# Layer one's last 1280 tokens moved into the block-product program of layer two

## The edit

Layer one keeps its old program for the first 1024 tokens only. Its last 1280 tokens are two blocks of 640 that run in layer two's program: seven block products of 320 columns for each step, layer one's weights streamed for each block, relu and square (`square_of`) on VectorE, and scale and offset (`affine`) on ScalarE. There, `down` keeps the hidden slice of the weights stationary for 512 of the 640 tokens, so the result comes out with features on the partitions, and handles the last 128 tokens as layer two does; `turn` transposes these 128 afterwards. The program has 40 steps (16 and 24) where it had 24. Attention units are moved: the tiles of the last tokens are 128, 512 and 128 wide, the two of 128 are one unit for all heads (`WIDE`), and the last batch's keys and values are worked in steps 0 to 4 (`late_unit`). The second-layer weights `O` have two buffers instead of three.

```diff
@@ -29,20 +28,22 @@
     NP = H // PAIR
     J = 6
     SP = S // J
-    FULL = N // TILE
-    LAST = N - FULL * TILE
-    TILES = FULL + 1
+    SRC = (0, TILE, 1024, 1536, 1664, 2176)
+    WIDTH = (TILE, TILE, TILE, P, TILE, P)
+    TILES = 2
+    FIRST = FC * TILES
     STEPS = FC // NP
     NG = 4
     GF = FC // NG
...
-    CH = SUPER // P
+
+    BLOCKS = ((0, 1024, 320), (0, 1664, 320), (1, 0, 384), (1, 768, 384), (1, 1536, 384))
+    NB = len(BLOCKS)
+    HALF_MAX = 384
...
-        cbuf, _ = place("cbuf", [P, 4, HALF_T], F32, xhi_at[0])
+        x_home = ((chunk(16), chunk(0)), (weights + 107 * DM * 2, g_at))
+        w_home = ((xhi_at[0], chunk(32)), (chunk(9), xhi_at[1]))
+        o_home = (chunk(36), chunk(28))
+        X_hi = [place(f"X{i}_hi", [P, 7, 2, HALF_MAX], F32R, x_home[i][0])[0] for i in range(2)]
...
+        ORDER = ((4, 0, 1, 2, 3), (3, 4, 5, 0, 1, 2))
+        order = lambda k: ORDER[BLOCKS[k][0]]
+        z_count = lambda k: sum(len(order(i)) for i in range(k))
+        act_count = lambda k: sum((len(order(i)) + 1) // 2 for i in range(k))
...
 
+        START = {1: (1, 0), 4: (1, 1), 7: (1, 2), 10: (1, 3), 13: (2, 0), 16: (2, 1), 19: (2, 2), 22: (2, 3)}
+        EXTRA = {17: (4, 0), 20: (3, 0), 23: (4, 1), 24: (4, 2), 26: (4, 3), 27: (5, 0)}
+        WIDE = (3, 5)
+        Q_ORDER = [(0, p) for p in range(NP)] + [at for _, at in sorted((START | EXTRA).items())]
...
+                here = xy[:, 0:NP, self.src:self.src + P] if self.wide else xy[:, p, self.src:self.src + self.w]
+                self.q = xy[:, p, start:start + TILE] if first else here if self.own else qbuf[:, 0:self.w]
                 self.v = (g_flat[0:SP, p, 0:PAIR * J * D].rearrange("s (h j e) -> s h j e", h=PAIR, j=J) if first else
...
+
+            return Unit(4, n) if 0 <= n < NP else None
...
+                   {3: ("B11", "T1"), 4: ("T2", "B22"), 5: ("T3", "B21"), 6: ("T4",)})
+        LATE_X = ({5: ("T1", "T3"), 6: ("T2", "T4")},
+                  {6: ("B11", "T1", "T2", "B22"), 7: ("T3", "B21", "T4")},
+                  {6: ("B11", "T1"), 7: ("T2", "B22", "T3", "B21", "T4")})
...
-                else:
-                    sp.wait_ge(down_done, n - 2 - (n - 3) // NJ)
+                    sp.wait_ge(h_ready, FIRST)
+                elif (n - 2) % NJ == NJ - 1:
+                    sp.wait_ge(z_ready, z_count((n - 2) // NJ + 1))
+                else:
+                    sp.wait_ge(down_done, n - 1 - (n - 2) // NJ)
...
+            def relu21(n):
+                act.wait_ge(bank_a_done, 4 * n + 4)
+                if n:
+                    act.wait_ge(G_ready, 4 * n)
+                nc.scalar.activation(h_half(n, "C21"), bank_a(n), ACT.Relu).then_inc(bank_a_taken, 1)
+
+            def affine(n, name):
+                act.wait_ge(squared[name], n + 1)
+                nc.scalar.activation(h_half(n, name), h_half(n, name), ACT.Identity, scale=s_col[:],
+                                     bias=b_col[:]).then_inc(affine_done[name], 1)
+
...
+            def stage_turn(k):
+                act.wait_ge(z_ready, z_count(k) + 1)
+                nc.scalar.activation(qbuf[:], Z[4], ACT.Copy).then_inc(turn_ready, 1)
...
+            def square_of(n, name):
+                if name == "C21":
+                    dve.wait_ge(bank_a_taken, 4 * n + 4)
+                else:
+                    dve.wait_ge({"C12": c12_done, "C22": c22_done, "C11": c11_done}[name], n + 1)
+                h = h_half(n, name)
+                nc.vector.scalar_tensor_tensor(h, h, 0.0, h, ALU.max, ALU.mult).then_inc(squared[name], 1)
 
...
+            def turn(k):
+                pe.wait_ge(turn_ready, k + 1)
+                for i in range(KC):
+                    last = nc.tensor.transpose(Z[4][:, i * P:(i + 1) * P], qbuf[:, i * P:(i + 1) * P], ident[:])
+                last.then_inc(turned, 1)
...
+                    for m in range(XPASS):
+                        if layer(n) or i == 4:
+                            cols = slice(i * P, (i + 1) * P)
+                            a, w = ((0, hi), (0, lo), (1, hi))[m]
+                            last = nc.tensor.matmul(Z[i], g2[:, f, a, cols], w[:, f, :], start=(j == 0 and f == 0 and m == 0),
+                                                    stop=(j == NJ - 1 and f == 1 and m == XPASS - 1))
+                        else:
+                            a, w = ((0, hi), (1, hi), (0, lo))[m]
+                            last = nc.tensor.matmul(Z[i], w[:, f, i * P:(i + 1) * P], g2[:, f, a, 0:TILE],
+                                                    start=(j == 0 and f == 0 and m == 0),
+                                                    stop=(j == NJ - 1 and f == 1 and m == XPASS - 1))
...
             product(0, "P2")
             for n in range(1, NSTEP):
                 product(n, "P1")
-                down(n - 1, 3)
+                down(n - 1, 0)
+                if late_unit(n - 1):
+                    kv_product(late_unit(n - 1))
                 product(n, "P5")
                 product(n, "P6")
-                down(n - 1, 4)
+                down(n - 1, 1)
                 product(n, "P3")
-                down(n - 1, 5)
+                down(n - 1, 2)
+                if n in (NJ, 2 * NJ):
+                    turn(n // NJ - 1)
+                if late_unit(n - 1):
+                    x_product(late_unit(n - 1))
+                if n == NP + 1:
+                    x_product(Unit(5, 0))
                 product(n, "P7")
-                down(n - 1, 0)
+                down(n - 1, 3)
                 product(n, "P2")
                 product(n, "P4")
-                down(n - 1, 1)
-                down(n - 1, 2)
-            for i in ORDER:
-                down(NSTEP - 1, i)
+                for q in range(4, len(order((n - 1) // NJ))):
+                    down(n - 1, q)
```

More of the change, by code:

```diff
@@ L168, in x_high, with layer @@
[L168 to L172, removed]
-            return xy[:, 2 * (i % 2):2 * (i % 2) + 2, at:at + 2 * P]
[L175 to L178, removed]
+        def layer(n):
+            return BLOCKS[n // NJ][0]
@@ new lines, in half_of, with x_half, x_raw, x_low @@
+        def half_of(n):
+            return BLOCKS[n // NJ][2]
+        def x_half(tensor, k, name):
+            rows, half = B_PART[name]
+            _, at, w = BLOCKS[k]
+            return tensor[:, 2 * rows:2 * rows + 2, at + w * half:at + w * (half + 1)]
+        def x_raw(k, name):
+            return T_raw[k % 2][:, T_UNIT[name], :, 0:BLOCKS[k][2]] if name in T_UNIT else x_half(xy, k, name)
+        def x_low(k, name):
+            return T_lo[k % 2][:, T_UNIT[name], :, 0:BLOCKS[k][2]] if name in T_UNIT else x_half(xlo, k, name)
@@ new lines, in x_high, with staged @@
+        def x_high(k, name):
+            return X_hi[k % 2][:, X_UNIT[name], :, 0:BLOCKS[k][2]]
+        ORDER = ((4, 0, 1, 2, 3), (3, 4, 5, 0, 1, 2))
+        order = lambda k: ORDER[BLOCKS[k][0]]
+        z_count = lambda k: sum(len(order(i)) for i in range(k))
+        act_count = lambda k: sum((len(order(i)) + 1) // 2 for i in range(k))
+        dve_count = lambda k: sum(len(order(i)) // 2 for i in range(k))
+        def staged(k, i):
+            l, at, _ = BLOCKS[k]
+            if l == 0:
+                return xy[:, 0:KC, at + TILE:at + TILE + P] if i == 4 else xy[:, i, at:at + TILE]
+            at += 2 * P * (i // 2)
+            return xy[:, 2 * (i % 2):2 * (i % 2) + 2, at:at + 2 * P]
@@ L286, in linear_attention_moe_kernel @@
         ha_taken, sq_done, ghi_done = sem("ha_taken"), sem("sq_done"), sem("ghi_done")
[L288 removed]
+        W_in, O_in = [sem(f"W{i}_in") for i in range(2)], [sem(f"O{i}_in") for i in range(2)]
         S_done = sem("S_done")
@@ L346, in load_q @@
                 if not n.fresh:
-                    sp.wait_ge(qT_done, n.u)
+                    sp.wait_ge(qT_done, Unit(*Q_ORDER[[i for i in range(n.qi) if Q_ORDER[i] in START.values()][-1]]).qi + 1)
                 for b, r0, r1, s0, s1 in n.parts:
@@ L687, in G_high, with gate @@
+            def gate(n, name):
+                (mish if layer(n) else affine)(n, name)
             def G_high(n, name):
-                if name == "C21":
+                if layer(n) == 0:
+                    act.wait_ge(affine_done[name], n + 1)
+                elif name == "C21":
                     act.wait_ge(bank_a_taken, 4 * n + 4)
                 else:
-                    act.wait_ge(mish_done, 3 * n + ("C12", "C22", "C11").index(name) + 1)
-                nc.scalar.activation(g_half(n, name, 0), h_half(name), ACT.Copy).then_inc(G_hi_done, 1)
@@ L708, in _ @@
                     W_high(n + 1, 1)
-                if leave:
-                    take_z(st - 1, 3)
-                mish(n, "C12")
+                if leave and BLOCKS[k - 1][0] == 0:
+                    stage_turn(k - 1)
+                elif leave:
+                    take_z(k - 1, 0)
+                gate(n, "C12")
                 G_high(n, "C12")
                 take_p(n, "P7")
```

(70 more changed lines are left out.)

583 lines of the change are left out of this document (333 added, 250 removed).

## What the kernel has to compute

```python
q_s = softmax(q over head_dim);  k_s = softmax(k over tokens)     # shifted by the max, + 1e-9 in the sum
x = q_s @ (k_s^T @ v)                                             # per head, then heads side by side
h = x @ w_in;   r = np.maximum(h, 0.0);  g = s * (r * r) + b;   x = g @ w_out        # layer one
h = x @ w_in2;  g = h * np.tanh(log(1 + exp(h)));               return g @ w_out2    # layer two
```

## Where the time went without the edit

| | |
|---|---|
| time, median of 3 runs | 831.98 us (831.96 to 832.44) |
| profiled execution, its time | 831.71 us |
| profiled execution, its span | 829.9 us |
| TensorE busy | 820.8 us, 99% of the span, 4366 matmuls |
| VectorE busy | 441.4 us, 53% |
| ScalarE busy | 389.0 us, 47% |
| GpSimd busy | 114.2 us, 14% |
| DMA | 53.13 MB, mean 64 GB/s |
| chain that ended last | TensorE 97% of the span |

### Its profile

How to read it: one execution, slowest core, us unless ns; L and a number is a source line. 1 busy time by engine, 2 the same in 40 slices (tenths; PEclk the granted TensorE clock), 3 DMA queues, 4 the chain that set the end, 5 groups by cost and what they waited for, 6 DMA issues and landing times.

```text
span 829.9 us, 10832 instructions
## 1 busy us (share of the span) xinstructions
PE 820.8 (99%) x4366; PEld 708.6 (85%) x4366; DVE 441.4 (53%) x653; ACT 389.0 (47%) x656; POOL 114.2 (14%) x127
## 2 busy tenths in 40 slices
PE   7999999999999999999999999999999999999998
PEld 5788888888888889998888889899899899898896
DVE  6887656553454545542537555545555545445432
ACT  6654434332333333443235665655566655555552
POOL 5100000000000000010001131221131231131210
PEclk9999999999999999999999999999999999999999
DMA  9912201111110101000010311312411322411202
GB/s 264 345 46 54 57 16 38 42 42 36 36 36 19 31 0 27 13 26 1 0 51 26 102 52 51 101 52 89 132 59 51 87 66 86 128 67 51 79 24 76
DMA packets 88658, 53.13 MB, mean 64 GB/s; under 512 B 46112, under 2 KB 78880, under 8 KB 88608
## 3 DMA queue, kind: packets, MB, share of 16 engines
q1 hardware_dynamic: 87648, 51.33, 21.6%
q10 hardware_dynamic: 960, 1.11, 0.5%
HBM read 47.71 MB, written 4.72 MB: 63 GB/s over the span
## 4 chain that ended last, share of the span: by engine, by line
PE 97%; DMA 1%; DVE 1%; POOL 0%; ACTq 0%; issue 0%; DVEq 0%
PE banks L1145 24%; PE banks L1088 24%; PE banks L1070 24%; PE banks L1121 21%; PE banks L1053 2%; PE banks L1027 1%; DMA q_raw<-in_q_dram 1%; PE banks L1040 1%; DVE qsum L802 0%; POOL xy L485 0%; DVE ksum L752 0%; ACTq L341 0%; DVE xy L969 0%; DVE xy L744 0%; DVE qmax L784 0%
## 5 line engine op out<-in xcount | busy, mean ns | idle before, releaser
L1145 PE MATMUL banks<-O_hi,G 128*128 128x512 f32 x576 | 198.1, 392 | 0.1
L1088 PE MATMUL banks<-g,wout_hi 128*128 128x512 f32 (+1 forms) x640 | 183.3, 371 | 0.0
L1088 PEld LDWEIGHTS banks<-g,wout_hi 128*128 128x128 f32 x640 | 115.1, 189 | 19.9
L1145 PEld LDWEIGHTS banks<-O_hi,G 128*128 128x128 f32 x576 | 108.1, 188 | 19.7 <-issue 0.4
L1070 PE MATMUL banks<-xhi,win_hi 128*128 128x512 f32 (+1 forms) x320 | 122.8, 384 | 0.0
L1070 PE MATMUL banks<-xhi,win_lo 128*128 128x512 f32 (+1 forms) x320 | 117.9, 369 | 0.0
L1088 PE MATMUL banks<-g,wout_lo 128*128 128x512 f32 (+1 forms) x320 | 117.8, 368 | 0.0
L1070 PE MATMUL banks<-xlo,win_hi 128*128 128x512 f32 (+1 forms) x320 | 117.8, 368 | 0.0
L598 ACT ACTIVATE g_raw<-banks 128x512 f32<-128x512 f32 (+1 forms) x80 | 44.3, 554 | 150.9 <-PE banks L1088 150.0
L857 DVE SCALAR_TENSOR_TENSOR g_raw<-g_raw,s_col 128x512 f32<-128x512 f32 (+1 forms) x80 | 55.7, 697 | 111.5 <-ACT g_raw L598 111.2
L1145 PE MATMUL banks<-O,G 128*128 128x512 f32 x288 | 113.5, 394 | 0.0
(11 more groups left out here) (102 smaller groups left out, 1088.1 us busy)
## 6 DMA issues: line engine op xcount, KB each, us to landing
O_raw<-in_moe_w_out_dram SPq DMA_DIRECT2D x24, 512.0 KB, 3.6
W_raw<-in_moe_w_in_dram SPq DMA_DIRECT2D x24, 256.0 KB, 2.8
W_raw<-in_moe_w_in_dram SPq DMA_DIRECT2D x48, 128.0 KB, 2.8
out_dram<-xy SPq DMA_DIRECT2D x18, 256.0 KB, 2.7
kbuf<-in_k_dram SPq DMA_DIRECT2D x24, 144.0 KB, 3.3
g_flat<-in_v_dram SPq DMA_DIRECT2D x24, 144.0 KB, 3.4
win_raw<-in_moe_w_in_dram SPq DMA_DIRECT2D x3, 1024.0 KB, 11.6
wout_raw<-in_moe_w_out_dram SPq DMA_DIRECT2D x3, 1024.0 KB, 13.1
```

Of the source, the lines that this page charges most:

```text
L1088: last = nc.tensor.matmul(Y[i][:, 0:w], a[:, f, cols], g[:, slot(c), m, 0:w], start=(f == 0 and n == 0), stop=(f == FC - 1 and n == XPASS ...
L1145: last = nc.tensor.matmul(Z[i], G[n % 2][:, f, a, cols], w[n % 3][:, f, :], start=(j == 0 and f == 0 and m == 0), stop=(j == NJ - 1 and f ...
```

## Timing with the edit

The kernel now needs 2.2% more time.

The changed kernel takes 850.46 us (median of 4 runs, 848.89 to 851.08), the kernel before 832.00 us (831.96 to 832.44) beside it. The ratio is 1.0221, interval 1.0208 to 1.0233. That is 18.5 us slower, where 9.5 us faster was forecast.

What follows compares the result with a forecast made beforehand. The prediction took TensorE, 99% busy and 97% of the chain, to set the time. From 832.0 us it took 11.5 for columns, added 1 for turns and 1 for waits: 822.5 us, range 819.5 to 827.5.

Steps and rivals of the forecast that it cites:

- 147 ns for 320 columns: Block products on TensorE: a straight line of about 13 ns plus 0.418 ns a column gives 147 ns each.
- 13.0 us for a step: Each of 16 new steps on TensorE: 42 matmuls of 320 columns and 30 of 512, 13.0 us in all.
- The turn: Added on TensorE: two turns of four transposes, 0.44 us each, about 1 us in the sum.
- the gain of columns: Layer one's last 1280 tokens: 208.5 us instead of 220, one up product in eight fewer, saving 11.5 us.
- the term for TensorE's waits: New steps with last-batch keys or five X splits: short TensorE waits, 1 to 2 us together, 1 in the sum.
- VectorE's busy time: Each new step: eleven operations of 320 columns plus the weight splits, 8.5 to 9.5 us of 13.0.
- the way to the other side: VectorE and ScalarE can't keep the 13.0 us step: 0.9 us wait in 16 steps, 834.5 us; slower has chance 0.04.

## Looking back

### Why the prediction was wrong

**What held.** The prediction priced the block products from the distances of matmuls at 256, 384 and 512 columns and got 147 ns for 320 columns and 13.0 us for a step. Measured were 147 ns and, in the one step without a wait, 13.06 us. The turn (four transposes that put the last 128 tokens of a block in place), forecast at 0.44 us, took 0.4 us from its first start to the next product's. So the gain of columns, 11.5 us for 16 steps, is there wherever TensorE does not wait.

**The step that failed** is the term for TensorE's waits: "There I expect short waits of TensorE, of some tenths each, 1 to 2 us together", with 1 us in the sum. By the distances of its matmuls TensorE lost an estimated 25.9 us to waits for VectorE and ScalarE, and 4.9 us at half clock behind three of them. That turns 9.5 us faster into 18.5 us slower (850.5 against 832.0 us). The main cause is where the elementwise work stands in the order of the engines beside TensorE: with the same work at other places the kernel took 830.0 us.

**Why that term was so small.** The prediction compared VectorE's busy time with the length of a step: 8.5 to 9.5 of 13.0 us. The busy time was right (9.0 us) and the conclusion wrong. Each engine works in a fixed order, and most of VectorE's free time in a step is one hole of 3 us before the first sum; from there to the step's end it is full. What is added in that stretch can make the next product late, though the share of busy time still looks low. The prediction named late chains on VectorE and ScalarE as the way to the other side, but as 0.9 us in each of 16 steps, and gave "slower" a chance of 0.04; the waits were 4.7 us ahead of step 0, up to 2.1 us at places in steps 1 to 8, and 0.5 to 0.6 us in steps 10 to 13.

**Which pieces.** Each was found by an edit alone. The largest is the last batch's keys, which the change moves into steps 0 to 3: without their shift the kernel took 841.1 us, 9.4 us less. With only GpSimd's reduce left out it was 847.2 us, 3.2 us less, so about a third of it is that GpSimd, after a reduce over partitions, idles for 7 to 8 us before its next plain operation, and the sums of the streamed weights are plain operations. The second is the first split of the new program's input, which VectorE makes behind its work for the last slice of the old program: made one slice earlier, 843.9 us, 6.6 us less. The third is the split of the down weights, 1.2 us in VectorE's full stretch: moved behind the last square, 846.4 us, 4.1 us less. Together the three gave 16.9 us, 833.6 us. The rest lies in the turn, the input splits of the second block and the end of step 0; moving those gave 1 us at most.

**Could it have been read beforehand?** In part. The change puts column maxima between weight sums in GpSimd's order, and the trace of the kernel before has one such pair: a reduce ends at 274.2 us and the next operation comes 7.0 us later with nothing to wait for.

```profile
273.54 0.70 POOL L476 PARTITION_ALL_REDUCE kcol<-kmax  x1 [17.40 <-DVE kmax L776]
281.23 0.65 POOL L520 TENSOR_TENSOR spare<-spare 96x1 f32<-96x1 f32 x1 [6.99 <-issue]
```

There it was off the path. That the first input split stands behind the low part of the last slice can be read in the code.

**Is it the amount of work, or its place?** For most of the loss the place. A kernel that does the whole function, with VectorE and ScalarE busy as long as in the changed one (512.9 and 480.8 against 513.8 and 481.7 us) but the key maxima, the input split, the down weights' split and some smaller pieces at other places, took 830.0 us, ratio to the kernel before 0.9978 (0.9969 to 0.9987). That is 20.4 us less than the changed kernel, and still 7.5 us above the 822.5 us of the prediction. Part of the rest can be placed by its steps: against 13.06 us for a step without a wait (15.1 with the keys' matmuls, 0.4 more with a turn), steps 1 and 7 to 9 are 3.7 us too long together and steps 10 to 15 1.8 us. Why is open; two kernels that spread the input splits of the second block moved the waits and gained nothing that could be told.

### What to carry to other kernels

When TensorE is 99% busy and a change shortens its stages, the engines beside it must be checked by order, not by share: for each product, what has to be finished before it and what stands ahead of that in its engine's queue. A piece in the full stretch of an engine can cost the bottleneck up to its length: a split of 1.2 us there cost about 0.5 us a step. A hole helps only if the piece's own input is there in time: the same split moved ahead into VectorE's hole of 3 us made the kernel 3.1 us slower, because its high part came at the hole's end, and moved behind the work that was due first it made it 4.1 us faster. Moving work in from another stage brings its habits along, as the reduce on GpSimd did; put such a thing where the idle time behind it ends before the engine is needed again.

### What the runs showed of the hardware

- GpSimd idles 6.7 to 8.5 us between a partition reduce and the next tensor operation, every time and in every kernel here, with no instruction in the profile. The reduce itself is over by then: in the changed kernel VectorE's shift, which needs its result, starts at 39.25 us, 0.9 us behind the end of the reduce. What GpSimd does in this time no run shows. The Trainium skill, "GPSIMD Engine Reference", 2.1 Instruction dispatch, has about 6 us for the first call of freshly loaded code, also without a visible instruction; here it is a little more, and it comes back each time a plain operation follows a reduce.
- VectorE and GpSimd slow each other. In the changed kernel VectorE's low part of a block of the input, 640 columns, took 0.82 us alone and 1.35 us beside GpSimd's sums; the low part of the down weights took 1.22 us alone and, in the kernel that makes it ahead of the first sum, 1.71 us partly beside them; and one of GpSimd's sums took 0.73 us alone and up to 1.46 us. The Trainium skill, "GPSIMD Engine Reference", 8. Key points, says that the two share their way to SBUF for operations with two SBUF inputs; the trace agrees.
- A wait of TensorE can cost more than itself. Behind waits of 4.7 us, of 2.1 and 1.0 us close together, and of 1.8 us the granted clock fell to half, and 1.5 to 1.8 us more were lost each time. It does not follow every such wait: in the kernel that splits the down weights ahead of the first sum the clock stayed full behind waits of 2.1 us (at 236.6 us) and 1.6 us (at 340.9 us).
- ScalarE's scale and offset of 320 columns with both factors as columns takes 652 ns in the changed kernel, the copy of as much from SBUF into the high part 472 ns.
